# Identity transposes moved to the opening of an attention and feed-forward kernel

**Profile.** The page is one execution under the profiler, slowest core; times in us unless marked ns, Lnnn a source line. Parts: engine busy times, 40 slices in busy tenths (PEclk is TensorE's granted clock), DMA queues, the critical chain, the costliest instruction groups (busy, mean ns, idle before and its releaser), DMA issues.

```text
span 1023.9 us, 17788 instructions
## 1 busy us (share of the span) xinstructions
PE 1009.5 (99%) x6401; PEld 930.6 (91%) x6401; DVE 548.5 (54%) x1388; ACT 486.5 (48%) x1157; POOL 552.1 (54%) x548
## 2 busy tenths in 40 slices
PE   8989999999999999999999999999999999999998
PEld 7889999999999999999999998888888888888898
DVE  5687657656465566556655366452433525343355
ACT  5677767767566556666653243340322304022222
POOL 6587877866765786667765454642314214231322
PEclk7999999999999999999999999999999999999999
DMA  7484322321322312323311244011001101100010
GB/s 228 165 276 122 118 81 67 120 66 52 105 63 70 121 56 71 113 71 90 104 56 33 71 165 188 1 42 41 1 1 42 41 0 41 41 0 0 21 42 21
DMA packets 42284, 76.96 MB, mean 75 GB/s; under 512 B 4384, under 2 KB 24928, under 8 KB 42208
## 3 DMA queue, kind: packets, MB, share of 16 engines
q1 hardware_dynamic: 40768, 70.73, 21.9%
q0 software_dynamic: 1440, 5.24, 1.6%
HBM read 62.16 MB, written 13.78 MB: 74 GB/s over the span
## 4 chain that ended last, share of the span: by engine, by line
PE 92%; DVE 3%; ACT 2%; issue 1%; POOL 1%; DMA 1%; DVEq 0%; SPq 0%; ACTq 0%
PE ps_u L727 28%; PE ps_u L741 28%; PE ps_s L741 10%; PE ps_s L727 10%; PE ps_t L682 5%; PE ps_o L707 3%; PE ps_s L669 3%; PE ps_s L667 3%; DVE w_lo L1036 1%; PE ps_o L703 1%; DMA qk_raw<-qk 1%; ACT prob L829 1%; PE ps_u L768 0%; DVE g_tmp L989 0%; POOL w_hi L1109 0%
## 5 line engine op out<-in xcount | busy, mean ns | idle before, releaser
L1147 POOL TENSOR_TENSOR g_lo<-g_tmp,g_hi 128x288 fp32r<-128x288 f32 (+3 forms) x208 | 198.7, 963 | 323.6 <-ACT g_hi L868 323.5
L741 PE MATMUL ps_u<-g_hi,w_hi 128*128 128x288 f32 (+3 forms) x672 | 214.4, 319 | 0.8 <-DVE y_sum L1016 0.4
L727 PE MATMUL ps_u<-x_hi,w_hi 128*128 128x288 f32 (+3 forms) x664 | 212.4, 320 | 0.8 <-DVE g_tmp L991 0.8
L741 PE MATMUL ps_u<-g_hi,w_lo 128*128 128x288 f32 (+3 forms) x672 | 210.7, 313 | 0.0
L741 PE MATMUL ps_u<-g_lo,w_hi 128*128 128x288 f32 (+3 forms) x672 | 210.6, 313 | 0.0
L727 PE MATMUL ps_u<-x_hi,w_lo 128*128 128x288 f32 (+3 forms) x664 | 208.4, 314 | 0.0
L727 PE MATMUL ps_u<-x_lo,w_hi 128*128 128x288 f32 (+3 forms) x664 | 208.3, 314 | 0.0
L873 ACT ACTIVATE g_tmp<-g_tmp,half_col 128x512 f32<-128x512 f32 (+1 forms) x80 | 54.6, 682 | 282.4 <-DVE g_tmp L1000 282.4
L1130 POOL TENSOR_TENSOR prob<-prob,rden 128x512 f32<-128x512 f32 (+3 forms) x160 | 126.3, 815 | 93.9 <-DVE rden L961 93.8
L741 PEld LDWEIGHTS ps_u<-g_hi,w_hi 128*128 128x128 f32 x672 | 126.4, 188 | 7.5 <-DVE y_sum L1016 0.7
L741 PEld LDWEIGHTS ps_u<-g_lo,w_hi 128*128 128x128 f32 x672 | 126.5, 188 | 6.0
(11 more groups left out here) (98 smaller groups left out, 1793.5 us busy)
## 6 DMA issues: line engine op xcount, KB each, us to landing
w_raw<-w SPq DMA_DIRECT2D x32, 512.0 KB, 6.8
qk_raw<-qk SPq DMA_DIRECT2D x32, 384.0 KB, 3.3
qk_raw<-qk SPq DMA_DIRECT2D x16, 448.0 KB, 3.5
w_hi<-w POOLq DMA_DIRECT2D x10, 512.0 KB, 5.1
v_raw<-v SPq DMA_DIRECT2D x32, 160.0 KB, 2.2
y<-y_sum SPq DMA_DIRECT2D x4, 1024.0 KB, 4.3
x_raw<-y_scratch SPq DMA_DIRECT2D x4, 768.0 KB, 4.3
y_scratch<-y_sum SPq DMA_DIRECT2D x4, 576.0 KB, 3.6
```

What stands on the lines that cost most here:

```text
L727: last = nc.tensor.matmul(unit_bank(T, u), w[:, fc, P * k:P * k + P], x[:, k, 0:n], start=(k == 0 and x is xh and w is w_hi), stop=(k == K ...
L741: last = nc.tensor.matmul(unit_bank(T, u), w[:, fc, DM + P * m:DM + P * m + P], x[:, c, 0:n], start=(c == 0 and w is w_hi and x is gh), st ...
L1147: nc.gpsimd.tensor_tensor(gl[:, fc % HALF, 0:w], gt[:, fc % RING, 0:w], gh[:, fc % HALF, 0:w].bitcast(F32), ALU.subtract).then_inc(s_glo, 1)
```

**Old kernel.**

| what | value |
|---|---|
| time, median of 3 | 1024.76 us (1022.39 to 1025.52) |
| the profiled execution | 1025.68 us, its span 1023.9 us |
| TensorE busy (matmul) | 1009.5 us, 99% |
| VectorE, ScalarE, GpSimd busy | 548.5, 486.5, 552.1 us |
| mean granted TensorE clock | 0.993 |
| chain that ended last | PE 92%, DVE 3%, ACT 2% |

**Task.**

```python
# attention: B, H, S, D = 4, 8, 576, 64
scores = matmul(q, k.T) / sqrt(D)
cum = cumsum(log(clip(f, 1e-4, 1)))
decay = cum[:, None] - cum[None, :]
scores = where(causal, -1e9, scores + decay)
attn = exp(scores - max(scores)); attn = attn / (sum(attn) + 1e-9)
x = (attn @ v)                      # 2304 tokens x 512 after joining the heads
# layer 1: d_ff 2048
h = x @ w_in;  x = (max(h, 0) + alpha * min(h, 0)) @ w_out
# layer 2: d_ff 2048
h = x @ w_in;  g = where(h >= 1, h, where(h <= -1, 0, (h + 1)**2 / 4));  y = g @ w_out
```

**Change tried.** The opening has 46 identity transposes instead of 32. Behind the last score tile of pass 0 come 5, behind that of pass 1 come 11. The groups of 5 at the turns and value products of the first set are gone.

```diff
-BUSY_START = 32
-BUSY_BETWEEN = 5
+BUSY_START = 46
+BUSY_SCORES = (5, 11)
...
                 if kind == "turn":
                     turn(what[1], what[2])
-                if kind in ("turn", "value") and what[1] < H:
-                    keep_busy(BUSY_BETWEEN)
+                if kind == "score" and what[1] < len(BUSY_SCORES) and what[2] == len(shape_of(what[1]).tiles) - 1:
+                    keep_busy(BUSY_SCORES[what[1]])
                 if kind == "value":
                     value(what[1], what[2])
```

**Forecast.** The first 42 us were taken as bound by a first-set pass through all engines, with TensorE the bound at half clock. Six 3.0 us passes from 18.0 end at 36.0, not 42.32: 6.3 us less, giving 1019 us, range 1014.5 to 1024.

**After the run.** Change in run time: +0.26%.

The changed kernel takes 1026.84 us (median of 15 runs, 1023.52 to 1028.0) against 1023.55 us before (15 runs, 1021.69 to 1025.52): the ratio is 1.0026, with a 95% interval of 1.0017 to 1.0034. It is slower by a quarter of a per cent. The profiled execution took 1025.53 us with a span of 1023.7 us and a mean granted clock of 0.987.

A forecast was written before the change was run, and what follows sets the result against it.

The forecast's parts named there:

- The opening holds the clock past 13.1 us, for about 0.3 us: Opening of first set: added transposes leave no idle stretch, keeping TensorE at 2.4 GHz through 13.1 us; price about 0.3 us.
- The second turn stays bound to GpSimd: Second pass of first set: GpSimd's normalizing, ending at 17.94 us, holds the second turn at 18.0 instead of 19.15 us.
- Bare passes of 3.0 us at full clock: First set from 18.0 us: passes of 3.0 us set by GpSimd, VectorE and ScalarE; six end at 36.0, not 42.32.
- The clock may hold through 30% idle time: Bare first set: TensorE idle about 30%, yet the clock may hold, as with 3.15 busy of 5.00 us at 1.00.
- If the clock falls anyway, 2 to 3 us are still saved: First set, clock falling near 17 us: passes of some 4.2 us at half clock without fillers still save 2 to 3 us.
- The rival with 1028 us: Clock falls in bare passes and at first feed-forward units: 6 us of matmuls double, early passes save 3; chance 0.08.
- Nearly all of the first set's shift reaches the end: Behind the first set: loads start by the same progress, so nearly all of the 6.3 us gain reaches the end.

**Why the prediction was wrong.**

The forecast was 1019 us, a gain of about 6 from 1024.76 us; the change costs about 3 us. **The main cause is the removal of the groups of five transposes inside the passes of the first set, because TensorE then stays at 1.2 GHz for longer:** for 27 us (19.4 to 46.7) in a trace of the changed kernel, for 14 and 10 us at this place in two of the kernel before. Removing them alone gives 1027.09 us, 1.0032 of the time before (1.0021 to 1.0042), the same as the whole change beside it (1.0031, 1.0018 to 1.0045); with the new opening and the groups of five kept the kernel takes 1022.74 us (0.9992, 0.9979 to 1.0006). Over their runs the kernel before has a mean granted clock of 0.990 to 0.997 and the changed one of 0.983 to 0.987. At half speed for a time t the mean falls by t / (2 x span), so that is 6 to 20 us before and 27 to 35 us after.

Where the time goes (in us), from an execution of before at its median (span 1021.7 us) and one of the changed kernel (1025.8 us). A turn is the transposing of a pass's probabilities, the mark from which passes are counted here:

| stretch | before | changed | difference |
|---|---|---|---|
| up to the first turn | 13.10 | 13.28 | +0.18 |
| first to second turn | 6.05 | 4.83 | -1.22 |
| second to last turn | 20.11 | 22.97 | +2.86 |
| last turn to the first full feed-forward unit | 6.90 | 8.33 | +1.43 |
| the rest | 975.5 | 976.4 | +0.9 |

The first four add up to 3.25 us, the size of the measured loss of 3.29 us; the rest differs by 1.8 us even between two executions of the changed kernel.

Point by point:

- **The opening holds the clock past 13.1 us, for about 0.3 us: right.** The clock is 1.00 up to 19.4 us, and the first scores start at 8.90 instead of 8.60 us. But with the groups of five kept, the new opening alone gained nothing clear of the scatter (1022.74 us against 1023.82). The Trainium skill, "TensorE: Matmul & The Clock Gate", Part 1, has the clock of TensorE in two states, 1.2 and 2.4 GHz; this case's trace agrees, with 0.50 and 1.00 and nothing between that lasts.
- **The second turn stays bound to GpSimd: right.** Forecast 18.0 us, measured 18.11 us; it is 18.05 us with the removal alone, at half clock.
- **Bare passes of 3.0 us at full clock (passes without the groups of five): right for a pass, wrong for the set.** In a variant with 21 more transposes in the idle stretch up to the second turn, one bare pass took 2.97 us, with TensorE idle for 17% of it where 30% was forecast. But the next took 5.35 us, because VectorE stood 2.02 us on the load of a weight chunk, and the clock fell. I had left the weight chunk's load out of the sum.
- **The clock may hold through 30% idle time: the step that failed.** It rested on one stretch with 3.15 us of work in 5.00 us (37% idle) and a clock of 1.00. The share of 30% was meant for passes of 3.0 us, but the prediction itself had the first one last from 13.1 to 18.0 us. In the changed kernel that pass has 2.58 us of work in 4.82 us, 46% idle, and the clock falls 1.3 us behind it. An execution of the kernel before shows how weak the argument was: there the clock fell at 54.8 us, at the end of a stretch with 2.69 us of work in 5.00.
- **If the clock falls anyway, 2 to 3 us are still saved: wrong, and this decided the sign.** The bare pass at half clock was sized nearly right (3.88 us for 4.2 forecast). What was left out is the return. Six passes of 4.2 us from 18.0 us end at 43.2, which is later than the 42.32 of the kernel before; a saving of 2 to 3 us needs the clock back after about three of them, and I gave no reason for that. With the groups of five the clock was back at 20.7 and 26.0 us in two traces, and most passes then take about 3.35 us, less than a bare pass at half clock. Without them it is back at 46.7 us, so that the five passes from 21.52 us on all run at half clock (3.88 us where nothing else holds them up, 3.2 to 4.7 us in two traces), and so do most of the first feed-forward matmuls: 8.33 us from the last turn to the first full unit, for 6.90. I also took the last turn of before at 42.32 us from a long execution; in one at the median it is 39.26 us.
- **The rival with 1028 us** had the clock low into the first feed-forward units, which is what happened, and its chance of 0.08 was far too low. That its time is near the measured one is in part luck: it had the passes save 3 us and the feed-forward units lose 6, where by the table the loss is 1.8 us up to the last turn and 1.4 us behind it.
- **Nearly all of the first set's shift reaches the end: right within the scatter.** From the first full feed-forward unit to the end it is 974.6 to 976.4 us in seven traces of the kernel before, the changed one and three variants.

I had treated the groups of five as pure cost: 2.5 us of each slow pass. They were the reason why there were only one or two slow passes. The bare passes kept TensorE busy for 17.55 of 17.57 us and did not bring the clock back, and with products of 64 rows and 64 columns in place of the transposes it stayed at 0.50 through 66 us without any idle time (1061.33 us). The Trainium skill, "TensorE: Matmul & The Clock Gate", Part 1, says that "activity releases the throttle"; the returns at 20.7 and 26.0 us with the groups of five agree with it, and the two stretches just named do not, as long as busy time in the profile is taken for activity.

**What to carry to other kernels.**

When a filler is taken away, work out two clocks, not one: whether the clock falls, and when it comes back without the filler, and charge the lower level to all work up to that return. A group that looks like pure cost at the lower level (1.27 us) can be what ends that level. And before a difference of half a per cent is predicted from one trace, ask whether that trace is a typical execution: the one here was 2 us above the median, and of the 6.3 us that were forecast for its last turn, 3.06 us were already there in an execution at the median (39.26 us for 42.32).

**What was not expected of the hardware.**

- TensorE busy without a gap did not bring its clock back by itself: 66.00 of 66.00 us busy at 0.50 with products of 64 rows and 64 columns between the attention's own matmuls, against a return after 10 to 14 us with 128 by 128 transposes in the same places.
- In the changed kernel the clock fell with no single wait over 1.53 us, behind a pass with 2.58 us of work in 4.82; with the groups of five in that pass, 3.67 us in 4.84, it held.
- The moment of the fall and of the return is not fixed for a kernel: in two executions of the kernel before the clock was low from 12.4 to 26.0 us and from 10.5 to 20.7 us, and the second had another dip from 54.8 to 58.2 us. That moves the first feed-forward unit by 3.06 us (49.22 and 46.16).
- Five plain float32 products of 64 rows and 64 columns ran as ten instructions and took 2.39 us at the lower level, where five identity transposes of 128 by 128 took 1.27 us.
